# Attention in units of two head pairs every second step, in a fused attention and two-layer MLP kernel

**Profiler page.** How to read it: one execution, slowest core, us unless ns; L and a number is a source line. 1 busy time by engine, 2 the same in 40 slices (tenths; PEclk the granted TensorE clock), 3 DMA queues, 4 the chain that set the end, 5 groups by cost and what they waited for, 6 DMA issues and landing times.

```text
span 1008.4 us, 24355 instructions
## 1 busy us (share of the span) xinstructions
PE 979.0 (97%) x9476; PEld 801.9 (80%) x9476; DVE 660.3 (65%) x1421; ACT 644.3 (64%) x1456; POOL 374.2 (37%) x663
## 2 busy tenths in 40 slices
PE   4978999999999999999999999999999999999998
PEld 3866788888888887888878888888888888888886
DVE  6776776655655665665553345877768777777775
ACT  6765665545555555545554667877777777787775
POOL 7878776666656666655620340000000000000000
PEclk9999999999999999999999999999999999999999
DMA  5234341211121121111103232000000000000000
GB/s 171 65 84 130 108 123 51 86 45 45 46 78 47 53 76 44 51 55 61 29 6 134 90 94 95 32 1 32 32 32 7 26 31 0 0 31 0 32 1 31
DMA packets 24614, 54.33 MB, mean 54 GB/s; under 512 B 4928, under 2 KB 12736, under 8 KB 24512
## 3 DMA queue, kind: packets, MB, share of 16 engines
q1 hardware_dynamic: 22640, 43.43, 14.5%
q10 hardware_dynamic: 1872, 9.49, 2.3%
HBM read 41.10 MB, written 9.44 MB: 50 GB/s over the span
## 4 chain that ended last, share of the span: by engine, by line
PE 93%; DVE 2%; DMA 2%; SPq 1%; ACT 1%; issue 1%; POOL 0%; DVEq 0%; ACTq 0%; POOLq 0%
PE acc L979 41%; PE hid L963 29%; PE lev L963 10%; PE lev L1022 8%; PE tok L1040 2%; PE tok L1045 2%; DMA arena<-rk_t 2%; DVE scores L569 1%; SPq L304 1%; PE lev L1006 1%; ACT scores L819 0%; PE hid L1022 0%; PE acc L1040 0%; DVE w_lo L654 0%; DVE x_parts L587 0%
## 5 line engine op out<-in xcount | busy, mean ns | idle before, releaser
L963 PE MATMUL hid<-x_parts,w_hi 128*128 128x512 f32 x864 | 291.1, 391 | 3.6 <-DVE w_lo L654 3.6
L979 PE MATMUL acc<-g_hi,w_hi 128*128 128x512 f32 x576 | 233.2, 405 | 0.0
L979 PE MATMUL acc<-g_hi,w_lo 128*128 128x512 f32 x576 | 224.8, 390 | 0.0
L963 PEld LDWEIGHTS hid<-x_parts,w_hi 128*128 128x128 f32 x864 | 163.0, 189 | 38.1 <-issue 4.0
L660 DVE SCALAR_TENSOR_TENSOR hid<-relu_neg,neg_slope,hid 128x512 f32<-128x512 f32 x96 | 72.5, 756 | 170.0 <-ACT hid L856 169.8
L855 ACT ACTIVATE relu_neg<-hid 128x512 f32<-128x512 f32 x96 | 57.2, 596 | 197.6 <-PE hid L963 197.6
L963 PE MATMUL hid<-x_parts,w_lo 128*128 128x512 f32 x432 | 168.8, 391 | 0.0
L979 PE MATMUL acc<-g_lo,w_hi 128*128 128x512 f32 x576 | 162.1, 390 | 0.0
L569 DVE COPY_PREDICATED scores<-mask,lev 128x128 f32<-128x128 int8 x425 | 152.1, 358 | 11.5 <-issue 0.4
L293 POOL TENSOR_TENSOR arena<-arena,power_rev 112x128 f32<-112x128 f32 x228 | 94.4, 448 | 141.8 <-PE lev L1022 141.0
L979 PEld LDWEIGHTS acc<-g_hi,w_hi 128*128 128x128 f32 x576 | 108.0, 188 | 23.8 <-issue 0.2
(11 more groups left out here) (91 smaller groups left out, 1393.1 us busy)
## 6 DMA issues: line engine op xcount, KB each, us to landing
w_raw<-weights SPq DMA_DIRECT2D x32, 384.0 KB, 3.6
arena<-rkv SPq DMA_DIRECT2D x24, 384.0 KB, 3.5
arena<-rk_t SPq DMA_DIRECT2D x48, 192.0 KB, 3.5
arena<-rkv SPq DMA_DIRECT2D x24, 192.0 KB, 2.7
x_dram<-result ACTq DMA_DIRECT2D x6, 768.0 KB, 3.5
arena<-x_dram SPq DMA_DIRECT2D x6, 768.0 KB, 4.3
out<-result ACTq DMA_DIRECT2D x6, 768.0 KB, 3.3
x_parts<-y SPq DMA_DIRECT2D x141, 16.0 KB, 1.9
```

Source lines behind the costliest of these rows:

```text
L963: last = nc.tensor.matmul(to[:, 0:TILE], w[:, j, kt * P:(kt + 1) * P], x[:, par, kt], start=x is x_hi and w is w_hi and kt == 0, stop=x is ...
L979: last = nc.tensor.matmul(acc[d][:, 0:TILE], w[:, j, cols], g[:, j % RING], start=j == 0 and g is g_hi and w is w_hi, stop=j == STEPS - 1 ...
```

**Starting point.**

| | before |
|---|---|
| median of 3 runs | 1008.93 us (1008.21 to 1009.55) |
| the profiled execution: its time / its span | 1010.13 us / 1008.4 us |
| TensorE matmul busy | 979.0 us (97%) |
| VectorE, ScalarE busy | 660.3 us, 644.3 us |
| GpSimd busy | 374.2 us |
| TensorE busy in the first 60 us of the span | 42.0 us |
| TensorE busy from 120 to 560 us of the span | all of it |
| TensorE's share of the chain that ended last | 93% |

**Task.**

```python
for t in range(S):                                   # 768 tokens
    cur = einsum('bhd,bhe->bhde', u[None] * k[t], v[t])
    y[:, :, t] = einsum('bhd,bhde->bhe', r[t], state + cur)
    state = w[None, :, :, None] * state + einsum('bhd,bhe->bhde', k[t], v[t])
x = y.transpose(0, 2, 1, 3).reshape(B * S, H * D)    # 3072 x 384
h = x @ w_in1;  x = (max(h, 0) + alpha * min(h, 0)) @ w_out1
h = x @ w_in2;  x = (h * tanh(softplus(h))) @ w_out2
```

**Modification.** A unit is now two pairs in one chunk (48 units). The first stage has 9 of them; afterwards every second step has one, with `attend` for the unit before it. In `lev` each of the four heads has 256 columns, and a level's results for the first and the second 64 tokens of a chunk stand in the same columns, on different partitions. VectorE therefore picks each token half by an instruction of its own, for four heads; ScalarE copies a high block of four heads by one instruction. The products that advance the state of a chunk are made for all four pairs at once, in the bank `tok` (or `acc1`), in a step of their own every four steps, and VectorE advances the four states by two instructions. In the steps, ScalarE's copies and VectorE's picks come after the split of the hidden values (`hi_part`, `lo_part`) instead of before it. At the start two clears of PSUM are left out, and GpSimd makes the diagonal's products first. The parts of the diff below leave out lines that only renumber semaphores, and removed lines of bodies that are shown above.

```diff
-AHEAD = 3
-UNITS = CHUNKS * PAIRS
-FIRST = CHUNKS_PER_TILE * PAIRS + AHEAD
+PER_CHUNK = PAIRS // 2
+UNITS = CHUNKS * PER_CHUNK
+FIRST = CHUNKS_PER_TILE * PER_CHUNK + 1
+QUARTER = CHUNK // 4
...
-        scores = sb("scores", [P, PAIRS, 2, CHUNK])
+        scores = sb("scores", [P, 2, 2, 2, CHUNK])
...
         def unit_at(s):
...
+            v = FIRST + s // 2
+            return v if s % 2 == 0 and v < UNITS else None
+        def chunk_ended_at(s):
+            v = FIRST + s // 2
+            return v // PER_CHUNK - 1 if s % 2 == 0 and v % PER_CHUNK == 0 and v <= UNITS else None
+        def chunk_summed_at(s):
+            c = (s + 17) // 4
+            return c if s % 4 == 3 and c < CHUNKS else None
...
+        def token_bank(rep, c):
+            return acc[1] if rep == 0 and c % 2 else tok
+        def level_banks(rep, x):
+            return hid_pair if rep == 0 and x else lev
+        def level_scores(banks, l):
+            first = l * QUARTER
+            return banks.rearrange("p q (u n) -> p (q u) n", u=2)[:, :, first:first + QUARTER * (1 + l // (LEVELS - 1))]
...
-                reached(pool, score_done, 4 * c - PAIRS)
+                reached(pool, av_done, 2 * c - 3)
...
+            products(0, 0, 1)
             scale_for_state(0, 0, 1)
-            products(0, 0, 1)
...
+            def advance_state(c, bank):
+                now, new = state[0:ROWS, c % 2], state[0:ROWS, 1 - c % 2]
+                reached(dve, av_done, PER_CHUNK * c)
+                if ends_sequence(c):
+                    nc.vector.memset(new, 0.0).then_inc(state_done, 2)
+                    return
+                nc.vector.tensor_tensor(new, now, spread(w_pow[0:ROWS, LEVELS], 2, D), ALU.mult).then_inc(state_done, 1)
+                dve.wait_ge(summed, c + 1 - (c + 1) // PER_SEQUENCE)
+                dve.wait_ge(state_done, 2 * c + 1)
+                nc.vector.tensor_tensor(new, new, bank[0:ROWS].rearrange("p (a n) -> p a n", a=PAIRS)[:, :, 0:D],
+                                        ALU.add).then_inc(state_done, 1)
+            def pick_scores(v, rep, between=None):
+                x = v % PER_CHUNK
+                dve.wait_ge(score_done, v + 1)
+                dve.wait_ge(high_picked, picked_through(v))
                 dve.sem_clear(pick_done)
+                done = 0
                 for l in range(low_levels(rep)):
                     m = 1 << l
...
+                    for half in range(2):
+                        rows, wanted = slice(HALF * half, HALF * (half + 1)), slice(QUARTER * half, QUARTER * (half + 1))
+                        src = level_scores(level_banks(rep, x), l)[rows].rearrange("p a (i m) -> p a i m", m=m)
+                        dst = scores[rows, x, :, :, rows].rearrange("p q u (i b m) -> p (q u) i b m", b=2, m=m)[:, :, :, 1]
+                        pick = spread(mask[rows, l, wanted].rearrange("p (i m) -> p i m", m=m), 1, 4)
+                        if l > 0:
+                            dve.wait_ge(pick_done, done - 1)
+                        done += 1
+                        nc.vector.copy_predicated(dst, pick, src).then_inc(
+                            pick_done if done < 2 * low_levels(rep) - 1 else mask_done, 1)
+                        if between:
+                            between(done)
...
+                for v in range(FIRST):
+                    c, x = divmod(v, PER_CHUNK)
                     between = None
...
+                    if c < CHUNKS_PER_TILE:
+                        dve.wait_ge(score_done, v + 1)
+                        level = scale_half(c + 1, x, False)
+                        between = lambda n: level(n - 1) if 1 < n <= LEVELS else None
+                    elif x == 0:
+                        x_lo_part(c - 1, 0, c - 1, token_bank(0, c - 1))
+                        split_lo(0)
+                    pick_scores(v, 0, between)
+                    if x == 0:
+                        if 0 < c < CHUNKS_PER_TILE:
+                            x_lo_part(c - 1, 0, c - 1, token_bank(0, c - 1))
+                        advance_state(c, token_bank(0, c))
                         sum_diagonal(c + 1, (c + 1) % 2)
...
+                for i in range(1, LAG1 + 1):
+                    split_lo(i)
...
+                    unit, ended, summing = unit_at(s), chunk_ended_at(s), chunk_summed_at(s)
                     activate(s, j)
-                    if s + FIRST <= UNITS and (s + FIRST) % PAIRS == 0:
-                        c = (s + FIRST) // PAIRS - 1
-                        x_lo_part(c, c // CHUNKS_PER_TILE % 2, c % CHUNKS_PER_TILE, tok)
-                    if unit:
-                        c, p = unit
-                        banks = level_banks(1, p)
-                        advance_state(c, c % 2, p, ends_sequence(c), banks[:, 0], 1)
-                        pick_scores(p, banks, 1)
+                    if ended is not None:
+                        x_lo_part(ended, ended // CHUNKS_PER_TILE % 2, ended % CHUNKS_PER_TILE, tok)
                     lo_part(s, j)
-                    if unit and c < CHUNKS - 1 and (p == 2 or s == 0):
-                        sum_diagonal(c + 1, (c + 1) % 2)
+                    if unit is not None:
+                        pick_scores(unit, 1)
+                    if summing is not None:
+                        advance_state(summing, tok)
+                        if summing < CHUNKS - 1:
+                            sum_diagonal(summing + 1, (summing + 1) % 2)
...
-            low = slice(0, (LOW - 1) * HALF)
-            for banks in (lev, hid_pair):
-                nc.scalar.activation(banks[:, :, low], spread(zeros, 1, 2), ACT.Copy)
-                nc.scalar.activation(banks[:, :, level_columns(0)], spread(zeros[:, 0:HALF], 1, 2), ACT.Copy
-                                     ).then_inc(zero_act, 1)
...
+            def copy_high(v, rep):
+                x = v % PER_CHUNK
+                act.wait_ge(score_done, v + 1)
+                act.wait_ge(fill_done, v + 1)
                 for l, b in high_blocks(rep):
                     m = 1 << l
...
+                fill_diagonal(FIRST)
...
+                    unit, ended, coming = unit_at(s), chunk_ended_at(s), unit_at(s + 1)
+                    if coming is not None:
+                        fill_diagonal(coming)
                     act.wait_ge(up_done, s + 1)
                     reached(act, g_done, s - 1)
                     nc.scalar.activation(relu_neg[:, j % 2], hid[j % 2][:, 0:TILE], ACT.Relu, scale=-1.0)
                     nc.scalar.activation(hid[j % 2][:, 0:TILE], hid[j % 2][:, 0:TILE], ACT.Relu).then_inc(relu_done, 1)
-                    if s + FIRST <= UNITS and (s + FIRST) % PAIRS == 0:
-                        end = (s + FIRST) // PAIRS - 1
-                        x_hi_part(end, end // CHUNKS_PER_TILE % 2, end % CHUNKS_PER_TILE, tok)
-                    if unit:
-                        copy_high(PAIRS * c + p, p, 1)
+                    if ended is not None:
+                        x_hi_part(ended, ended // CHUNKS_PER_TILE % 2, ended % CHUNKS_PER_TILE, tok)
                     if t == TILES and j >= 3:
                         split_hi(STEPS + j - 3)
                     hi_part(s, j)
+                    if unit is not None:
+                        copy_high(unit, 1)
...
+            def sum_state(c, rep):
+                pe.wait_ge(kstate_done, c + 1)
+                pe.wait_ge(v_in[c % 2], 16 * (c // 2 + 1))
+                reached(pe, xlo_done, c - 1 if rep == 0 else c)
+                for p in range(PAIRS):
                     for q in range(2):
                         rows = slice(HALF * q, HALF * (q + 1))
                         h = 2 * p + q
...
+                        last = nc.tensor.matmul(token_bank(rep, c)[rows, CHUNK * p:CHUNK * p + D], k_state[:, c % 2, p, rows],
+                                                rkv_tok[:, c % 2, 2, D * h:D * (h + 1)], start=True, stop=True)
+                last.then_inc(summed, 1)
+            def score(v, rep):
+                c, x = divmod(v, PER_CHUNK)
+                banks = level_banks(rep, x)
+                reached(pe, mask_done, 2 * (v - 1 if rep == 0 else v))
+                pe.wait_ge(key_done, v + 1)
+                pe.wait_ge(q_done[x], c + 1)
+                for u in range(2):
+                    for l in reversed(range(LEVELS)):
+                        if l:
+                            k = keys[:, x, l - 1].rearrange("p (a t) -> p a t", a=2)[:, u]
+                            t = queries[:, x, l - 1].rearrange("p (a t) -> p a t", a=2)[:, u]
+                        else:
+                            k = rk_rows[:, c % 2, 1, 2 * x + u]
+                            t = rk_rows[:, c % 2, 0, 2 * x + u].rearrange("p (i b) -> p i b", b=2)[:, :, 1]
+                        parts = 1 if l == LEVELS - 1 else 2
+                        for half in range(parts):
+                            tokens = slice(HALF * half, HALF * (half + 1))
```

(170 more changed lines are left out.)

41 lines of the change are left out of this document (11 added, 30 removed).

**Forecast.** TensorE sets the pace from about 76 us, before that a chain over VectorE, the SyncE queue and TensorE. Steps -6, first stage -1, first three steps -2, boundaries +2 give -7 us, about 1002 us, 80% between 993 and 1010 us.

**Outcome.** The edit hardly moved the run time (-0.31%).

| | before | changed |
|---|---|---|
| median, 14 runs each | 1009.24 us | 1006.71 us |
| ratio of times, 95% interval | | 0.9969 (0.9957 to 0.998) |
| profiled execution: time / span | 1010.13 / 1008.4 us | 1006.30 / 1004.4 us |

The change makes the kernel 2.5 us faster by the medians, 0.31% by the ratio. The page of the changed kernel: busy times, then the chain that ended last.

A forecast was written before the change was run, and what follows sets the result against it.

The forecast's parts named there:

- First stage: Before about 76 us: loop of VectorE, SyncE queue and row load grows about 1.5 us twice, yet first large matmul about 1 us earlier.
- First three steps: Steps right after the first stage: they stall less, as their picks no longer hold back the split; 2 us shorter.
- Steady steps: TensorE's steps: 38 interruptions of large matmuls go, 15 return; 0.3 us a chunk or more, 6 us over some 19 chunks.
- Tile boundaries: A tile's last chunk ends two steps before the tile instead of three; five boundaries may wait 0.5 us each, 2 us longer.
- The warning of a slower kernel: Doubled picks, 3.7 us in a row, delay VectorE's activation and hole writes; 0.3 us in 38 steps, 1013 us; slower 0.15.

**Why the prediction was right on the direction and wrong on the size.**

The prediction was 1002 us, 7 us faster; measured were 1006.71 us against 1009.24 us, 2.5 us faster. Term by term, with the profiled executions, which differ by 4.0 us:

- **First stage, forecast 1 us shorter: this step failed, it became 3.5 us longer.** The first large matmul starts at 79.58 us instead of 76.05 us. The forecast knew the loop that sets this stage: VectorE's `x_lo_part`, six hole writes in SyncE's queue, the load of the next chunk's rows behind them, VectorE's wait for these rows. It put the longer stretch between wait and `x_lo_part` at 1.5 us more, twice, so 3 us; it measured 2.5 us more (4.43 us instead of 1.95 us), and two loops took 1.9 and 1.8 us longer. To come to 1 us shorter it then set some 4 us against that, for an earlier diagonal, one unit fewer, and splits and `x_lo_part` placed ahead of the last picks, without a price for any of them. Of these only 0.9 us showed, between the last two `x_lo_part`. A unit fewer had little to give, as TensorE had time to spare: in the changed kernel it stood idle for 5 to 6 us in each of the two chunks with these loops. And the first loop began 0.65 us later, not earlier: TensorE's attend of a chunk's first unit now also waits for the state advance on VectorE, behind all picks and keys of that unit (the first attend, at 23.05 us, waited 3.42 us for it).
- **The main cause** is the doubled work of VectorE between the arrival of a chunk's rows and what others wait for: 4.43 us instead of 1.95 us. It acts at two places. Through the queue it makes the last rows come 1.93 us later. Behind these rows TensorE resumes 5.98 us after them instead of 1.70 us, and the first large matmul comes 18.73 us after them instead of 17.13 us, another 1.60 us. The forecast counted only the loop.
- **What runs show of it.** In the kernel before, with `x_lo_part` alone moved one unit later, the last rows come 3.55 us later, the first large matmul starts at 79.59 us, and the kernel takes 1015.47 us; that this start is the changed kernel's is chance, as there only 1.93 us lie in the rows. In the changed kernel, with `x_lo_part` alone ahead of the wait for rows, it starts at 77.07 us and the kernel takes 1004.16 us. With the state advance alone moved ahead of the wait it starts at 78.27 us, the kernel takes 1005.49 us, and TensorE waits 5 us as before, now for the picks. The two were not moved together, so the split into 1.93 and 1.60 us is read from the traces and not shown by a run of its own. A slower clock is not the cause: 104 score matmuls of the first stage take 3.20 us or less in the changed kernel, two groups of 52 in the kernel before 1.71 us each.
- **First three steps, forecast 2 us shorter:** 1.9 us shorter up to step 3 (18.97 us to 17.03 us after step 0). In step 4 0.7 us of it goes, where TensorE waits 2.25 us for a weight split on VectorE; the forecast had not seen that.
- **Steady steps, forecast 6 us shorter: 8.7 us shorter** between step 4 and 76, 0.48 us in each of 18 chunks. The mechanism was right and the estimate of 0.3 us a chunk or more low: it priced the interruptions, and named the state products made together without a price. In a chunk of four steps that went from 22.80 to 22.28 us, about 0.23 us come from three interruptions in place of four and 0.3 us from the small matmuls themselves, which take 5.26 us instead of 5.56 us: 16 state products in a row take 0.60 us, where four groups of four took 0.80 us, and the scores of two pairs 1.76 us instead of 1.86 us. Splitting each unit's scores into two groups again, at no new wait, cost 0.29 us a time and brought the kernel to 1016.34 us. The Trainium skill, TensorEngine Tiling (Array Packing), Key Properties, states that a change of tiling mode drains TensorE; the traces agree in so far as large and tiled matmuls that alternate cost 0.23 us each time, and no run here separates the drain from other causes.
- **Tile boundaries, forecast 2 us longer:** only the last one waits for hole writes at all, 0.37 us. But the last steps of the attention, 76 to 79, take 21.13 us instead of 18.84 us. One more pair falls into the steps, because the first stage does 18 pairs instead of 19, and the last attend needs a step later than before. The forecast counted the unit fewer as a gain of the first stage and did not book it here. That the total of +2.3 us is near the +2 us of the forecast is luck.

With these, +3.53 - 1.26 - 8.66 + 2.29 + 0.1 gives the -4.0 us of the two spans. In these two executions the first stage came out 4.5 us worse than forecast and the other terms together 1.5 us better, so 3.0 of the 7 us are missing. By the medians 4.5 us are missing, as they differ by only 2.5 us. The warning of a slower kernel, VectorE falling behind under picks of 3.7 us in a row, did not come true: they take 3.84 us and fit. That there is little room was shown when the scores ended 2.4 us later in a step: the kernel took 1037.21 us.

**What to carry to other kernels.**

When units become coarser, look at every loop that runs through a queue and back: what stands between the arrival of data and the instruction that lets the next load go is doubled with the unit, even if the engine's total work is unchanged. Put the instruction that frees the queue ahead of the wait for that queue's data; here that one move was worth another 2.6 us. Look also behind the last load, at what another engine waits for on the engine that now does twice as much in one go: 1.60 of the 3.53 us arose there. And alternate less often between small and large matmuls, as long as the engines behind them keep their place in the step.

**What the runs showed that was not expected.**

- Sixteen 128x48 products in a row take 0.60 us; in groups of four, between other small matmuls, each group took 0.20 us. So the same sixteen products took 0.60 or 0.80 us, by what stood between them.
- In the kernel before, the 52 score matmuls of a pair take 1.71 us in the first stage and 1.00 us in the steps, though the page gives a granted clock of 1.00 for both. Large matmuls start 0.43 us apart just after step 0 begins and 0.227 us apart some 5 us later, which by their 512 columns is 1.2 and 2.4 GHz. The trace explains it: its record of the granted clock begins only at 80.80 us, with the rise to 1.00, and the page shows 1.00 for all the time ahead of the first entry. In the changed kernel the record begins at 43.51 us, and from there it fits the matmuls: between 46.93 and 60.58 us it says 0.50, and a group of 104 starting in that stretch takes 3.20 us, while one that runs across the rise at 43.51 us takes 2.01 us:

```profile
43.08 2.01 PE L1032 MATMUL hid<-arena 48*64 48x64 f32 x104
...
53.15 3.20 PE L1032 MATMUL lev<-arena 48*64 48x64 f32 x104
```

- So the mean granted clock of 0.984 in the profile of the changed kernel, against 0.999 before, does not mean a slower TensorE. Where a page shows 1.00 from the start, check it by the spacing of equal matmuls.
- Two traces whose first large matmuls start 0.01 us apart (79.58 and 79.59 us) got there on different ways: the last rows came at 60.85 us in one and at 62.47 us in the other. An equal end time is no proof of an equal cause.
